# First stage of a recurrent attention and two gated layers: idle matmuls, order of the vector engine's work, weight loads and PSUM banks

**Trace summary.** The page is one execution under the profiler, slowest core; times in us unless marked ns, Lnnn a source line. Parts: engine busy times, 40 slices in busy tenths (PEclk is TensorE's granted clock), DMA queues, the critical chain, the costliest instruction groups (busy, mean ns, idle before and its releaser), DMA issues. The chain is left out here.

```text
span 1046.4 us, 25971 instructions
## 1 busy us (share of the span) xinstructions
PE 1026.2 (98%) x11308; PEld 888.9 (85%) x11308; DVE 523.8 (50%) x684; ACT 330.7 (32%) x557; POOL 247.9 (24%) x179
## 2 busy tenths in 40 slices
PE   7899999999999999999999999999999999999998
PEld 6788888888888888888888887888998989989888
DVE  5779846753775287347733222924506235062350
ACT  1424323132213322232223233623415134062340
POOL 4735612550354045214610131400000000000000
PEclk7779999999999999999999999999999999999999
DMA  7352150023002201410002201401010010100000
GB/s 271 105 215 95 36 175 31 33 86 99 32 33 101 84 33 33 147 37 32 32 3 85 97 1 61 118 19 46 8 51 2 15 45 8 33 20 15 15 3 27
DMA packets 21984, 62.28 MB, mean 60 GB/s; under 512 B 2944, under 2 KB 6272, under 8 KB 21888
## 3 DMA queue, kind: packets, MB, share of 16 engines
q1 hardware_dynamic: 21312, 59.72, 16.6%
q10 hardware_dynamic: 576, 1.13, 0.3%
HBM read 51.40 MB, written 9.44 MB: 58 GB/s over the span
## 5 line engine op out<-in xcount | busy, mean ns | idle before, releaser
L1327 DVE SCALAR_TENSOR_TENSOR sqr<-relu,sb_col 128x512 f32<-128x512 f32 x96 | 80.5, 840 | 209.1 <-ACT relu L1278 207.7
L1045 POOL TENSOR_TENSOR R<-R,arena 128x512 f32<-128x512 f32 x72 | 119.2, 1671 | 203.0 <-PE level_ps L404 186.7
L928 DVE TENSOR_TENSOR u_raw<-value_ps,u_raw 128x512 f32<-128x512 f32 x72 | 49.7, 691 | 155.9 <-PE value_ps L532 155.9
L728 ACT ACTIVATE u_raw<-gate_ps 128x512 f32<-128x512 f32 x72 | 43.1, 598 | 199.3 <-PE gate_ps L532 199.3
L1246 PE MATMUL o_ps<-wt_hi,g_hi 128*128 128x384 f32 x288 | 96.9, 336 | 0.0
L1246 PE MATMUL o_ps<-wt_hi,g_lo 128*128 128x384 f32 x288 | 96.8, 336 | 0.0
L1246 PE MATMUL o_ps<-wt_lo,g_hi 128*128 128x384 f32 x288 | 96.8, 336 | 0.0
L734 ACT ACTIVATE u_hi<-u_raw 128x512 fp32r<-128x512 f32 x72 | 45.5, 632 | 146.6 <-DVE u_raw L928 146.6
L544 PE MATMUL o_ps<-u_hi,wo_hi 128*128 128x512 f32 x216 | 88.7, 411 | 0.3
L532 PE MATMUL value_ps<-x_hi,w_hi 128*128 128x512 f32 x216 | 85.6, 396 | 0.0
L532 PE MATMUL gate_ps<-x_hi,w_hi 128*128 128x512 f32 x216 | 84.7, 392 | 0.6 <-DVE x_lo L902 0.6
(11 more groups left out here) (161 smaller groups left out, 2145.7 us busy)
## 6 DMA issues: line engine op xcount, KB each, us to landing
kr_nat<-kr SPq DMA_DIRECT2D x11, 768.0 KB, 4.4
K<-kT SPq DMA_DIRECT2D x12, 512.0 KB, 5.0
arena<-wT SPq DMA_DIRECT2D x12, 512.0 KB, 4.9
R<-rT SPq DMA_DIRECT2D x10, 512.0 KB, 3.6
w_raw<-wgv SPq DMA_DIRECT2D x12, 384.0 KB, 9.4
v_sb<-v SPq DMA_DIRECT2D x12, 384.0 KB, 4.6
x_scratch<-x_sb SPq DMA_DIRECT2D x18, 256.0 KB, 2.3
x_raw<-x_scratch SPq DMA_DIRECT2D x6, 768.0 KB, 4.5
```

The source lines that it names most:

```text
L928: dve.tensor_tensor(u[:, f % 2], value_ps[:], u[:, f % 2], ALU.mult).then_inc(u_done, 1)
L1045: pool.tensor_tensor(q, q, decay(blk, l, 0), ALU.mult).then_inc(rmul_done, 1)
L1327: dve.scalar_tensor_tensor(out=sq[f % 2][:], in0=relu[f % 2][:], scalar=sb_col[:, 0:1], in1=relu[f % 2][:], op0=ALU.mult, op1=ALU.mult).th ...
```

**Old kernel.**

| | us |
|---|---|
| median of 3 runs | 1048.69 (1046.72 to 1050.15) |
| the profiled execution | 1048.2, span 1046.4 |
| TensorE busy over the span | 1026.2 (98%) |
| first level of the second block starts, after 4.36 idle for its queries from DMA | 11.49 |
| level 5 of the first block ends | 36.7 |
| attend runs | 52.0 to 63.0 |
| first matmul of the gated layer starts | 70.24 |
| granted TensorE clock, 12 to 38 | 0.50 |
| granted clock, 40 to 52 | 1.00 |
| granted clock, 52 to 64 | 0.50 |
| granted clock from 66 on | 1.00 |

**Computes.**

```python
for t in range(S):                                   # attention; state is (B, H, D, D)
    cur = einsum('bhd,bhe->bhde', u[None] * k_t, v_t)            # the own term
    y[:, :, t] = einsum('bhd,bhde->bhe', r_t, state + cur)
    state = w_t[:, :, :, None] * state + einsum('bhd,bhe->bhde', k_t, v_t)
x = y.transpose(0, 2, 1, 3).reshape(B * S, H * D)
xn = x / sqrt(mean(x * x) + 1e-6) * rms_g            # gated layer
g = xn @ w_gate
x = (g * sigmoid(g) * (xn @ w_val)) @ w_out
r = maximum(x @ w_in, 0)                             # squared layer
out = (s * r * r + b) @ w_out2
```

**Patch.** In the first stage the eleven idle matmul pairs ahead of the first level and those behind levels 0 to 3 go; behind level 4 one stays for each block and behind level 5 there are two. Behind the top levels there are three in place of two, and four in place of two and eight in place of nine around the first turn of x. The first three loads of gate weights are issued once level 0 of the second block is done. ScalarE converts six of eight weight tiles ahead of copying the near tiles out of PSUM, and two later. VectorE makes the last doubling of the decay ahead of the last multiplication of the keys, and sums the first own term (alpha) behind the four state updates. The second turn of x writes the banks `tail_ps` and no longer waits for the low part of the first.

```diff
-    def turned_ps(s, k):
-        return o_ps[k] if s == 0 else tail_ps[k]
+    def turned_ps(s, k, blk=1):
+        return o_ps[k] if s == 0 and blk == 0 else tail_ps[k]
...
         sp.dma_start(g_col[:], a["g"]).then_inc(const_in, 16)
+        sp.wait_ge(level_done, level_no(0, 0, 1))
         for f in range(3):
             load_weights(f)
...
             if s == 0:
                 wait(pe, far_done, copied(0, 1))
-                wait(pe, xlo_done, KT if chunks[0] > 0 else 0)
...
-            pe.wait_ge(zeroed, 1)
-            keep_busy(11, value_ps, zeros)
             for l in range(LV - 1):
                 for blk in range(2):
                     level(0, l, blk)
-                    if l == 0 and blk == 1:
+                    if l == NEAR - 1 and blk == 0:
                         pe.wait_ge(eye_in, 16)
-                    if l > 0 or blk == 1:
-                        keep_busy(1, value_ps)
+                    if l >= NEAR - 1:
+                        keep_busy(l - NEAR + 2, value_ps)
             for blk in range(2):
                 top_level(0, blk)
-                keep_busy(2, value_ps)
+                keep_busy(3, value_ps)
...
             attend(0, 1)
-            keep_busy(2, gate_ps)
+            keep_busy(4, gate_ps)
             turn_x(0, range(0, C))
-            keep_busy(9, gate_ps)
+            keep_busy(8, gate_ps)
             turn_x(0, range(C, CH))
...
-            for f in range(8):
+            for f in range(6):
                 upper_weights(f)
             place_near(0)
...
             for j in range(2):
+                upper_weights(6 + j)
                 upper_out_weights(j)
...
             for blk in range(2):
+                double_decay(0, LV - 1, blk)
+            for blk in range(2):
                 multiply_keys(0, LV - 1, blk)
-            for blk in range(2):
-                double_decay(0, LV - 1, blk)
             first_own_products()
-            sum_alpha(0)
             for n in range(CH):
                 advance_state(0, n)
+            sum_alpha(0)
             lower_weights(0)
```

More of the change, by code:

```diff
@@ L521, in turn_x @@
                     y = y_sb[n][:].rearrange("p (i k) -> p k i", k=KT)
-                    mm = pe.transpose(turned_ps(s, k)[:, n * P:(n + 1) * P], y[:, k], eye[:])
+                    mm = pe.transpose(turned_ps(s, k, n // C)[:, n * P:(n + 1) * P], y[:, k], eye[:])
             mm.then_inc(xt_done, 1)
@@ L693, in first_x @@
                 cols = slice(blk * TB, (blk + 1) * TB)
-                act.activation(x_hi[:, k, cols], turned_ps(0, k)[:, cols], ACT.Copy,
+                act.activation(x_hi[:, k, cols], turned_ps(0, k, blk)[:, cols], ACT.Copy,
                                scale=g_col[:, k:k + 1]).then_inc(xhi_done, 1)
@@ L901, in first_lower_x @@
                 wait(dve, xhi_done, KT * blk + k + 1)
-                dve.scalar_tensor_tensor(out=x_lo[:, k, cols], in0=turned_ps(0, k)[:, cols], scalar=g_col[:, k:k + 1],
+                dve.scalar_tensor_tensor(out=x_lo[:, k, cols], in0=turned_ps(0, k, blk)[:, cols], scalar=g_col[:, k:k + 1],
                                          in1=x_hi[:, k, cols].bitcast(F32), op0=ALU.mult,
```

**Outcome.** Run time went down by 0.69%.

The changed kernel took 1040.58 us (median of 5 runs, 1039.77 to 1041.40) against 1047.44 us for the kernel before in the same comparison: a ratio of 0.9931, with a 95% interval of 0.9919 to 0.9944. The profiled execution took 1039.84 us with a span of 1038.1, against 1048.2 and 1046.4. The forecast was 1039.2, with a range of 1034.5 to 1044.5.

The account below looks back on a forecast made before the run. TensorE is the limit from 70.24 us, so the gain is how much earlier the first gated matmul starts. Terms 5.3+0.7+0.5+2.7+1.3=10.5, less about 1, give 9.5: 1039.2 us, 8 in 10 between 1034.5 and 1044.5.

Parts of the forecast that it names:

- The level rows: First stage's levels: without the idle pairs a level takes about 3.9 to 4.1 us, not 5.2; saves 5 to 5.5.
- The start: Second block's queries, whose wait ended at 11.49: weight loads out of their way give perhaps 0.7 us.
- The top level: Near copy no longer behind the eighth weight conversion (wait 1.27 us), but last doubling ahead of keys: 0 to 1.
- The states: Attend's wait of 3.14 us: doubling and sum no longer between keys and states; counted 2.5 to 3.
- the half of attend: Attend, 11 us at clock 0.50, may hold 1.00; not counted, as VectorE's queue would set the pace.
- The turn of x: Second turn of x waits for the first's low part and 18 idle matmuls; own banks give 1 to 2 us.
- The strongest way to the other side: Half clock from top level into first gated groups: 20 us of 512-column matmuls would cost 10, giving 1051; slower 0.05.

**Why the prediction was right, and where its sum was not.**

The forecast was 9.5 us less, by a first stage that ends earlier while the rest stays. The measured gain is 6.9 us. The direction and the range held; the sum was too large by a third, and its largest term was mis-sized by more than half. That the total still lies close to the forecast, 1040.6 for 1039.2, is in part luck, as 1.9 us of the measured gain come from places that the forecast took to stay as they were.

**The main cause of the gain** is that the first stage ends earlier: in the profiles the first gated matmul starts at 65.28 in place of 70.24, 5.0 us of the 6.9. Of these, 2.3 are there when the top level starts (37.89 against 40.16), and 2.7 come between it and the gated matmul (27.4 us against 30.1).

Behind the top level it is above all VectorE's new order. With only that order put back, this stretch took 29.7 us, 2.4 more, and the kernel 1043.4 us in place of 1040.6. (Its first gated matmul came 4.0 later, but 1.6 of that were a longer break in a row of level matmuls.) With the old order TensorE waited 3.15 us ahead of attend, the clock fell to 0.50 and attend took 11 us; with the new one it waited 1.55, the clock stayed at 1.00 and attend took 8. The own banks are worth 1.2 us (2.94 us from one low part of x to the next without them, 1.70 with them), which overlaps with the order. Ahead of the top level it is the idle matmuls: with them put back alone the top level started 1.2 us later, and the first gated matmul 1.1. The kernel then took 1044.4 us, 3.8 more, so by the whole time they count for more than the order; the rest of the 3.8 lies far behind the first stage, and is told below. The weight loads and conversions are worth nothing (1040.0 us with them put back).

VectorE's order alone, in the kernel before, took 1047.8 against 1048.8 us, with the first gated matmul 0.5 earlier. VectorE's own queue stood between the states and the first output addition there (58.45, and 57.70 before), the wait for the low part of x was still in place, and in that profile the clock rose only at 46.7, long after the 38 of before. Which of the three ate the gain is not separated; that the order pays only together with the other parts is what the times show.

**The level rows, counted at 5 to 5.5, gave 2.1.** This is the term that was mis-sized. The prediction took TensorE's and VectorE's busy time each for itself and the larger one, 3.9 to 4.1 us a level, as the new pace; it measured 4.6. Two things stood in the way. VectorE's key multiplication and GpSimd's query multiplication can't run at the same time: with the idle matmuls gone they fell out of step, and three key multiplications of 0.69 us took 1.6 to 1.8. The hint was in the trace before, where GpSimd's took 1.6 to 2.0 in the level rows. A version with their order fixed had no long ones, and yet its level 5 was at 34.0 against 33.6, because then the chain of one block, 1.93 us of matmuls at half clock and then both multiplications in turn, sets the pace. And single rows of matmuls were broken by gaps that no engine releases, 0.49 us in the changed kernel and up to 1.8 in its variants. They stand at fixed places of TensorE's stream of instructions, 127 or 128 matmuls apart, and with the gate weight loads held back they were gone. Instructions that arrive in blocks and late behind the data are the likely reason, but no run shows them on their way, and with the idle matmuls put back the rows were whole beside the same transfers. Of the 2.1, about 0.9 is the loss that the kernel before had by such a break (the row at 16.66 was followed by the next at 20.15, where others are 2.59 us apart); the idle matmuls put back alone returned only 1.2.

**The start, counted at 0.7, gave nothing.** The second block's level 0 started at 11.49 before, at 11.52 after, and at 11.48 with the loads put back to the start. The weights were never in the way of its queries.

**The top level, counted at 0.5, gave 0.2.** It started 2.27 us earlier, of which 2.1 are the level rows.

**The states, counted at 2.5 to 3 with no gain from the clock, gave 1.6 at attend's start and a loss and a gain behind it.** Attend starts 3.85 us earlier, 1.6 more than the top level, as VectorE's next operation (the own keys) took 2.59 in place of 0.94 beside GpSimd's. The first output addition is only 2.5 earlier: the prediction said that VectorE's queue would set the pace there, and with two weight tiles moved behind the additions it came 2.3 us earlier and the time fell to 1039.0. But the second block's additions are 3.7 us earlier (59.49 against 63.20), because they had waited for attend at half clock. So the half of attend that the prediction wrote off gave 1.2. It did not need all of the full clock: with the weight loads put back the clock was at half from 50.2 to 53.6, inside attend, and the second block's additions started at 59.61 and the first gated matmul at 65.40, as good as in the changed kernel.

**The turn of x, counted at 1 to 2, gave 1.3.** Right. The terms add up to 5.0: 2.1 + 0.2 + 1.6 - 1.4 + 1.2 + 1.3.

**The rest of the gain lies where the change edits nothing.** The 5.0 of the first stage were 5.1 when attention ended at 542 to 547 us. In the two profiles 1.8 more came at the handover to the squared layer, where the first output weights landed later in the kernel before, and 1.6 from a fall of the clock at 687 us, behind a wait of TensorE of 2.20 us that is 0.68 in the changed kernel. The medians differ by 1.9 more than 5.0. But these steps are not spread evenly over the versions. Of the fourteen kept profiles, the five of versions with the eleven idle matmuls ahead of the first level have the late handover four times (6.3 to 6.6 us from the first matmul of the squared layer to the first conversion behind it) and the fall of the clock three times; the nine without those matmuls have neither (4.5 to 4.8 us). By the medians, with the idle matmuls put back, 2.7 of the 3.8 us that it cost are behind the first gated matmul. So this part probably belongs to the change too. How idle matmuls in the first microseconds reach a handover 600 us later is open.

**The strongest way to the other side** was a clock at half from the top level into the gated groups. It did not come: the clock fell once, from 58.5 to 61.9, around the first turn of x.

**What to carry to other kernels.**

Where two engines can block each other, as VectorE and GpSimd did here, the sum of both their operations is one term of the pace, not the larger of the two; a padding that is taken off TensorE may be what kept them in step. Read how long an operation takes when it is released together with its neighbour's and when it is not, before counting on either. And a queue's order is worth most where it closes a gap just ahead of a stretch of small matmuls, but only if the queue behind that stretch is short: undo and do such a part alone, since here it was 2.8 us one way and 1.0 the other. And before such a part is given its price, measure its own stretch from a start that it doesn't touch: here 1.6 of the 4.0 us at the end of the stage had come from a break in another place.

**What the runs showed of the hardware.**

- The first row of 64 level matmuls took 1.14 us behind eleven idle pairs and 1.93 with nothing ahead of it. The Trainium skill, page "TensorE: Matmul & The Clock Gate", section "What's actually happening", says that the slow clock is the default and activity releases it. These rows agree, though the profile's clock column shows 1.00 for that stretch: it has nothing recorded before the first change.
- Rows of level matmuls did not hold the full clock: it fell at 16.1 us after a start at full clock, and at 17.6 with an idle pair behind each row. In both cases the fall came inside a wait of TensorE, of 2.25 us in one and 1.84 in the other.
- Ahead of attend, the clock fell behind waits of 3.14 and 3.15 us. Behind waits of 1.54 to 1.63 it fell in three profiles and held in four: the same wait of 1.55 gave both.
- Breaks inside rows of matmuls, which no engine releases, stood behind matmul 221, 348 or 349, 475 and 603 of TensorE's stream, in steps of 127 or 128 matmuls, in eleven of fourteen profiles. They lasted 0.20 to 1.82 us, and there was none in the two versions with fewer transfers beside the rows, nor in the one with the idle pairs put back.
- Two last doublings of 128 x 8 values took 1.86 us in all beside GpSimd's work, one of them 1.78 and the other 0.16, and 0.28 in all away from it.
